# In the slot with one score tile, the value product goes ahead of the scores

## The edit

In slots with one score tile (and in those with none, where the call does nothing) `qk(t)` now comes behind `pv`. In slots with two, both `qk` calls stay ahead, and the later call finds its tile made already. The calls of `flip` keep their places. From slot 12 on, the order differs in the fifth slot of every five, 29 times: value product, scores, transposes, where it was scores, value product, transposes.

```diff
             for t in range(TILES):
-                qk(t)
                 if t == VLAG:
                     pe.wait_ge(bev_done, GROUPS)
                     pe.wait_ge(c2_loaded, CONSTS2)
                 kts = PVAT[(t - VLAG) // NU % 2].get((t - VLAG) % NU, ()) if t >= VLAG else ()
                 early = t >= VLAG and (t - VLAG) % NU in TWO_SCORES
                 if early:
+                    qk(t)
                     qk(t + 1)
                     flip(t - LT)
                 if kts:
                     pv((t - VLAG) // NU, kts)
+                qk(t)
```

## The program it belongs to

```python
scores = scale * np.matmul(q, k.transpose(0, 1, 3, 2))      # q, k, v: (4, 8, 576, 64) float32
...
scores = scores + bias.transpose(2, 0, 1)[None, :, :, :]
scores = scores - np.max(scores, axis=-1, keepdims=True)
attn = np.exp(scores)
attn = attn / (np.sum(attn, axis=-1, keepdims=True) + 1e-09)
return np.matmul(attn, v).astype(np.float32)
...
logits = x @ w_gate                                         # x: (2304, 512), 8 experts, 2 kept
...
out[mask] += top2_w[mask, k, None] * (h @ w2[e])            # h = relu(x[mask] @ w1[e])
```

## Where the time went without the edit

| what | value |
|---|---|
| time, median of 3 runs | 773.32 us (772.9 to 773.43) |
| profiled execution, its own time | 775.86 us |
| its span | 774.0 us |
| PE busy | 739.0 us (95%) |
| PE weight loads (PEld) busy | 594.3 us (77%) |
| DVE busy | 506.6 us (65%) |
| ACT busy | 402.7 us (52%) |
| POOL busy | 375.6 us (49%) |
| first to last score matmul | 60.3 to 294.7 us |
| mean granted TensorE clock | 0.993 |

### Profiler output for the unedited kernel

One profiled execution on the slowest core, in us unless ns is written; L12 is line 12 of the kernel. 1 busy time (PEld: TensorE's weight loads), 2 busy tenths in 40 slices (PEclk: granted clock), 3 DMA queues, 4 the chain that ended last, 5 costly groups with the idle time before them and its releaser, 6 DMA issues.

```text
span 774.0 us, 18777 instructions
## 1 busy us (share of the span) xinstructions
PE 739.0 (95%) x6538; PEld 594.3 (77%) x6538; DVE 506.6 (65%) x1260; ACT 402.7 (52%) x874; POOL 375.6 (49%) x409
## 2 busy tenths in 40 slices
PE   4897999999999999999999999999999999999995
PEld 2335666666667665988898998998998988988984
DVE  6898998899899798895538347347256265274210
ACT  5997888888888897514424133233242242242200
POOL 0007999898898785035733334324424423423412
PEclk9999999999999999999999999999999999999998
DMA  7776444354354365308865764845835925934223
GB/s 162 212 229 165 120 134 108 101 160 111 101 156 118 85 185 195 85 16 266 204 207 98 166 182 95 192 134 108 239 88 95 282 54 107 265 80 70 43 28 41
DMA packets 73961, 106.12 MB, mean 137 GB/s; under 512 B 17184, under 2 KB 46368, under 8 KB 73888
## 3 DMA queue, kind: packets, MB, share of 16 engines
q1 hardware_dynamic: 62592, 82.16, 37.1%
q0 software_dynamic: 10720, 22.72, 16.1%
q10 hardware_dynamic: 576, 0.29, 0.2%
HBM read 66.12 MB, written 20.53 MB: 112 GB/s over the span
## 4 chain that ended last, share of the span: by engine, by line
PE 79%; DMA 4%; DVE 3%; issue 2%; ACT 1%; POOL 1%; POOLq 0%; SPq 0%; DVEq 0%; ACTq 0%
PE ps L869 26%; PE po L886 25%; PE po L779 10%; PE ps L688 8%; PE pt L710 8%; DMA out_rows<-ys,iscat 3%; DMA wraw<-in_mw 1%; PE pt L702 1%; DVE ohlo L1175 1%; DVE hT L1208 0%; DMA xg<-x_rows,rowi 0%; DVE wlo L1083 0%; PE po L755 0%; ACT work L1478 0%; POOL work L1717 0%
## 5 line engine op out<-in xcount | busy, mean ns | idle before, releaser
L886 PE MATMUL po<-whi,hT 128*128 128x512 f32 (+1 forms) x640 | 157.1, 394 | 1.0 <-ACT hT L1578 0.9
L869 PE MATMUL ps<-xT,whi 128*128 128x310 f32 (+1 forms) x960 | 156.5, 304 | 0.5 <-ACT xT L1626 0.5
L1770 POOL DMA_INDIRECT out_rows<-ys,iscat x35 | 65.6, 1873 | 165.5 <-DMA out_rows<-ys,iscat 100.8
L869 PEld LDWEIGHTS ps<-xT,whi 128*128 128x128 f32 x960 | 142.0, 189 | 1.4 <-issue 0.7
L886 PEld LDWEIGHTS po<-whi,hT 128*128 128x128 f32 (+1 forms) x640 | 119.3, 188 | 28.7 <-issue 1.1
L1382 DVE SCALAR_TENSOR_TENSOR hT<-ps,hT 128x310 fp32r<-128x310 f32 x112 | 53.8, 481 | 132.0 <-ACT hT L1644 132.0
L1644 ACT ACTIVATE hT<-ps 128x310 fp32r<-128x310 f32 x112 | 48.2, 431 | 162.6 <-PE ps L869 162.6
L1717 POOL TENSOR_SCALAR work<-work,rcp 128x576 f32<-128x576 f32 (+1 forms) x160 | 117.5, 746 | 31.1 <-DVE rcp L1064 30.8
L1478 ACT ACTIVATE work<-ns,nmax 128x576 f32<-128x576 f32 (+1 forms) x160 | 122.9, 768 | 3.2 <-DVE nmax L1051 3.1
L1051 DVE CUSTOM_DVE_ANT_0 ns<-ps,slab 128x576 f32<-128x576 f32 (+1 forms) x160 | 119.8, 750 | 6.1 <-PE ps L688 5.0
L710 PEld LDWEIGHTS pt<-cst,work 64*128 64x128 f32 (+1 forms) x1440 | 65.7, 136 | 48.6 <-issue 29.9
(11 more groups left out here) (184 smaller groups left out, 1017.4 us busy)
## 6 DMA issues: line engine op xcount, KB each, us to landing
wraw<-in_mw SPq DMA_DIRECT2D x40, 512.0 KB, 9.5
wraw<-in_mw SPq DMA_DIRECT2D x96, 128.0 KB, 4.5
slab<-work SPq DMA_DIRECT2D x33, 288.0 KB, 3.7
qraw<-in_qT SPq DMA_DIRECT2D x64, 144.0 KB, 2.9
xgb<-xg SPq DMA_DIRECT2D x120, 64.0 KB
out_rows<-zeros SPq DMA_DIRECT2D x32, 152.0 KB
kraw<-in_kT SPq DMA_DIRECT2D x64, 72.0 KB, 2.5
x_rows<-xnat SPq DMA_DIRECT2D x8, 576.0 KB, 4.6
```

What stands on the lines that cost most here:

```text
L869: mm = nc.tensor.matmul(ps[n % 4 // 2][:, n % 2, 0:w], w1s[i][pw][:, c, f * P:(f + 1) * P], x[px][:, c, :], start=j == 0 and c == 0, stop= ...
L886: mm = nc.tensor.matmul(po[0:m, (i + t) % 2, :], hT[px][:, at:at + m], w2s[i][pw][:, c, :], start=j == 0 and c == 0, stop=j == 2 and c == ...
L1770: nc.gpsimd.indirect_dma_start(out=out, out_offset=bass.IndirectOffsetOnAxis(ap=index, axis=0), in_=ys[i][:, :], in_offset=None, compute_o ...
```

## A guess before measuring

TensorE was taken to set the pace, the other engines close behind. Delay beyond slack, against TensorE's possible saving, gave net +0.07 us in each of 29 slots, about +2 us: 775.4 us, range 769.5 to 780.

## Measured

The edit cost 2.3% of the run time.

The changed kernel took 791.83 us (median of 6 runs, 790.69 to 798.97) against 773.44 us before (6 runs beside it). The ratio is 1.0228 with a 95% interval of 1.0198 to 1.0257: 15 to 20 us slower. 775.4 us had been predicted.

The account below looks back on a forecast made before the run.

Parts of the forecast that it names:

- What sets the pace: Where the change acts, TensorE is busy 39.79 of 40 us; VectorE, ScalarE and GpSimd each some 36.
- The direction, and the kind of cause: Late fifth-slot scores delay VectorE and hold up TensorE: about +2 us; chance of slower by over 0.2% 0.49.
- The delay: In the fifth slot, scores behind the value product end some 0.5 to 0.6 us later; VectorE already waited for them.
- The slack: VectorE's pass ends at 207.23, freeing the buffer for the next slot's second score tile, begun at 207.77: about 0.5 us.
- some 0.1 us more: Part of the scores' delay left after it eats all the slack of the next slot's second score tile.
- such a copy: VectorE's copy at 210.28 had waited 0.16 us, ends 0.3 us later, can hold up next transposes by some 0.1 us.
- 0.07 us net: Expected net loss in each of 29 fifth slots, about +2 us in all.
- What TensorE wins: One score tile took 0.70 us ahead of the value product, nearer 0.45 in the two-tile run; new order may save 0.1.
- the 0.1 us terms: Per slot: delay beyond the score-buffer slack, possible hold-up of next transposes, and saving from shape changes, some 0.1 us each.

## Afterwards

### Why the prediction was wrong, and where it was right

The attention works head by head, a head in five slots. The change moves the value product ahead of the scores in the fifth slot of each head, 29 times. VectorE's pass over these scores then frees the score buffer, and a copy behind the pass frees the buffer of the transposes.

**What sets the pace: right for before.** I took TensorE for the limit with the others close behind. Before, from 200 to 240 us, the chain of waits was TensorE's own work but for 0.5%, and VectorE, ScalarE and GpSimd were each busy for 36 us in 40.

**The direction, and the kind of cause: right.** The prediction said that the value product ahead of the scores makes VectorE's pass late, and that TensorE then waits for the buffers, and so forecast a loss, though one of 2 us only and with a chance of 0.49. The direction and the kind of wait are what the runs show. With TensorE's old order and VectorE's pass made late by an added copy, the kernel took 785.65 us against 775.88 us. With the new order and the chain through VectorE cut by 0.6 us (half the pass, and two small instructions moved behind the copy), it took 776.44 us against 775.65 us, a ratio of 1.0008. So the main cause of the 2.3% is that VectorE's pass comes late, and that TensorE then waits for the copy behind it, which frees the buffer of the transposes: 0.58 us in each of 29 slots. Against the old order with the same half pass (ratio 0.9984) some 0.24% are left open.

**The delay: mis-sized.** I took the scores, and so the pass, to come 0.5 to 0.6 us later, and compared that with the old timetable. Measured against TensorE's own transposes in the same slot, the pass went from 0.49 us ahead of them to 0.23 us behind, 0.72 us.

**The slack: the step that failed.** I gave the chain about 0.5 us, by looking at one consumer only, the second score tile of the next slot, and so got "some 0.1 us more". The tighter one is the transposes behind that tile. VectorE works in order: pass (0.76 us), a small sum and a reciprocal, then the copy out of the transposes' buffer, and TensorE may not transpose before that copy is done. In the kernel before, the copy ended some 0.15 us ahead of those transposes (once at 208.02 us, where they began at 208.17; 0.13 to 0.17 us in 22 of the first 28 such places); in the kernels where it holds TensorE, the distance is 0.10 us. The true slack of that link was 0.05 us. The copy had also waited for the fifth slot's own transposes and not for VectorE (it began 0.04 us behind their end), and with a late pass it began 0.09 us sooner behind the pass's start, so the slack was 0.14 us in all. I did name such a copy, but the wrong one, three microseconds further on, with 0.16 us of slack. The sum should have been 0.72 less 0.14, 0.58 us a slot, where I wrote 0.07 us net: 16.8 us and not 2. Moving only the two small instructions from before the copy to behind it took the changed kernel from 791.83 us (ratio to the kernel before 1.0228) to 784.27 us (1.0107), which shows that the copy was the last link. What was left there, 8.4 us or 0.29 us a slot, is the wait for the score buffer alone, for which I had written 0.1 us: the pass comes 0.72 us late and not 0.5 to 0.6, and after the wait the first pair of score matmuls takes 0.24 us to the second, where in a running series it takes 0.13.

**What TensorE wins: nothing.** I credited 0.1 us a slot for saved changes of shape between the scores and the value product. From the fourth transposes to the fifth it was 1.73 us before and 1.79 us after; 0.06 us came back behind the fifth transposes. The 0.70 us that one score tile seemed to take before was in part the overlap with transposes that still ran.

**The range.** 769.5 to 780 us was built on the 0.1 us terms, so the errors in the slack and in the delay put the time outside it.

### What to carry to other kernels

When work is moved ahead of something that another engine waits for, follow that engine in its own order past the first thing that it hands back, and compare the delay with the smallest slack on the whole way, not with the slack of the consumer that comes to mind. Here the first hand-back had 0.5 us to spare and the second, 0.8 us later on the same engine, 0.05 us. Measure the slack as the end of the releasing instruction to the start of the released one, less that same distance where the release is known to bind (0.10 us here), and measure the delay against the waiting engine's own later groups, whose place moves as well.

On a chain with two such hand-backs, a relief gives no more than its own length, and relief of the last link alone no more than the distance to the other. Half the pass (0.30 us, ahead of both hand-backs) left the kernel 1.2% slower, the copy 0.28 us sooner left it 1.1% slower, and both together left it level.

### What the runs showed of the hardware that I had not expected

- TensorE's busy time hides such waits. In the same 40 us it fell from 39.79 to 38.56 us, 3%, while a head got 8% longer (7.29 to 7.87 us). The list of its waits does not show them either: the score matmuls' wait for VectorE is 2.7 us in all after the change and was 3.2 us before. All idle time ahead of the first score matmuls shows a part, 7.0 us where it was 3.7. The reason is in the rows: the last score pair before the transposes is shown with 0.29 or 0.30 us, though in a running series the next pair comes after 0.13 us. So of the 0.36 us to the late transposes (212.05 to 212.41) only 0.07 us look idle. The start-to-start distances of groups show it. The Trainium skill, Perfetto Trace Analysis, section Identifying the Most-Contended Engine, says that the busy share of matmuls is not a good measure of how close TensorE is to its limit; this case agrees.
- Score matmuls in one half of the array's rows started while transposes in the other half were still running: the first one stands alone at 205.63 us before the change, with transposes starting until 205.68. The Trainium skill, TensorEngine Tiling (Array Packing), section Key Properties, says that different tiles can load and multiply in parallel; the trace agrees. So the start of a group can lie inside the one before it, and the distance between two starts is not the price of the first.
- After a wait or behind a value product, the first pair of score matmuls took 0.24 us to the second pair (211.67 to 211.91 us in the changed kernel, and 0.23 to 0.24 us in all 29 such places), where a pair in a running series takes 0.13 us.
